# A rational-function layer in chunks of 512 tokens and steps of 128 units instead of 256 and 256

### What is the reference?

```python
def _moe2_ref(x, w_in, w_out, a, b):        # the last of three stages, the one that changes
    h = x @ w_in                            # (1536, 512) @ (512, 2048)
    h2 = h * h
    h3 = h2 * h
    P = a[0] + a[1] * h + a[2] * h2 + a[3] * h3
    Q = 1.0 + np.abs(b[0]) * np.abs(h) + np.abs(b[1]) * h2
    g = P / (Q + 1e-06)
    return (g @ w_out).astype(np.float32)   # (1536, 2048) @ (2048, 512)

def reference(**kwargs):
    ...
    attn_out = _attn_ref(**attn_kwargs)     # attention within clusters, 2 x 8 heads, 768 x 64
    x = np.ascontiguousarray(attn_out.transpose(0, 2, 1, 3)).reshape(B * S, H * D)
    x = _moe_ref(x=x, **moe_kwargs)         # 1536 tokens, 8 experts, top 1
    return _moe2_ref(x=x, **moe2_kwargs)
```

### What was edited?

The layer goes through three chunks of 512 tokens and, in each, sixteen steps of 128 units, so that a first product moves 512 tokens at once and a step still has 128 x 512 values. The four tiles of a chunk's result take banks 6, 7, 2 and 3, and the first products alternate between banks 0 and 1. YL lies in the same memory as YT, so that the low parts of a chunk's features are written over the features themselves (their high parts go to LX), and the results are later written over the low parts, from where they are scattered with the sorted token numbers. The layer's loops over chunks are unrolled. VectorE takes eight weight low parts between steps instead of six, and none ahead of the first. The last step is computed in two halves of 256 tokens, VectorE taking the low part, and the last second products are put in another order. (The lines of the diff that only follow from this are left out.)

```diff
@@ -22,7 +22,10 @@
 KD = DM // P
 CH = 256
 NCH = TOK // CH
-PAIRS = FF // CH
+LC = 512
+NLC = TOK // LC
+LT = LC // P
+STEPS = FF // P
...
+        with nc.sbuf_tensor("YL", [P, KD, TOK + CH], F32R) as YL:
+            pass
         YT = sb("YT", [P, KD, TOK + CH])
         slot1 = weight_slot(1)
         RAW, LOW, HIGH = zip(slot0, slot1)
...
-        XH = [sb(f"XH{i}", [P, KD, CH], F32R) for i in range(2)]
-        XL = [sb(f"XL{i}", [P, KD, CH], F32R) for i in range(2)]
+        with nc.sbuf_tensor("XH", [P, KD, CH], F32R) as XH, nc.sbuf_tensor("XL", [P, KD, CH], F32R) as XL:
+            pass
+        LX = [sb(f"LX{i}", [P, KD, LC], F32R) for i in range(2)]
...
-        OUT = sb("OUT", [P, 2, DM])
-        AH = sb("AH", [P, 2 * CH])
+        AH = sb("AH", [P, LC])
+        last_den = sb("last_den", [P, LC // 2])
+        U = [sb(f"U{i}", [P, LC]) for i in range(2)]
...
+        out_bank = tuple(PS[:, b, :] for b in (6, 7, 2, 3))
+        GH, GL = (x[:, :, :].rearrange("p (g a) t -> p g (a t)", a=2) for x in (HH, HL))
+        def own(x, c, k):
+            return x[:, k, c * LC:(c + 1) * LC]
+        def den_of(s, done=0):
+            if done:
+                return last_den[:, :]
+            return PS[:, 4 + s % 2, 0:LC // 2 if s == NLC * STEPS - 1 else LC]
+        parts = (slice(0, LC // 2), slice(LC // 2, LC))
+        def low_count(matrix, p):
+            order = (tuple((E, n) for n in range(5)) + ((E + 1, 0), (E + 1, 1), (E, 5), (E + 1, 2), (E, 6), (E + 1, 3), (E, 7), (E + 1, 4)))
+            return 8 * E + order.index((matrix, p)) + 1
...
-            def first_product(c, j, cpar, start):
-                s = PAIRS * c + j
+            def first_product(c, j, start):
+                s = STEPS * c + j
                 if j == 0 and not start:
-                    pe.wait_ge(yl_done, c)
-                if start:
-                    pe.wait_ge(w_low, 8 * E + (10 if j == 7 else j + 1))
-                if needed(s - 3):
-                    pe.wait_ge(w_done, s - 3)
-                if start and j == 0:
-                    pe.wait_ge(first_low, 1)
-                    hidden(PS[:, j % 4, :], j, 0, cpar, every[:2])
-                    pe.wait_ge(first_low, 2)
-                    hidden(PS[:, j % 4, :], j, 0, cpar, every[2:]).then_inc(g3_done, 1)
-                else:
-                    hidden(PS[:, j % 4, :], j, 0, cpar).then_inc(g3_done, 1)
+                    pe.wait_ge(yl_done, KD * c)
+                if start and j % 2 == 0:
+                    pe.wait_ge(w_low, low_count(E, j // 2))
+                if needed(s - 1):
+                    pe.wait_ge(w_done, s - 1)
+                for k in range(KD):
+                    if start and j == 0 and k % 2 == 0:
+                        pe.wait_ge(first_low, k // 2 + 1)
+                    m = slice(k * CH + (j % 2) * P, k * CH + (j % 2 + 1) * P)
+                    last = cut_products(PS[:, j % 2, :], HIGH[0][:, j // 2, m], LOW[0][:, j // 2, m], LX[(c + 1) % 2][:, k, :],
+                                        own(YL, c, k), k == 0, k == KD - 1)
+                last.then_inc(g3_done, 1)
+            def second_tile(c, j, t):
+                tok = slice(t * P, (t + 1) * P)
+                m = slice((j % 2) * DM, (j % 2 + 1) * DM)
+                last = cut_products(out_bank[t], GH[:, j % 4, tok], GL[:, j % 4, tok], HIGH[1][:, j // 2, m], LOW[1][:, j // 2, m],
+                                    j == 0, j == STEPS - 1)
+                if j == STEPS - 1 and t < LT - 1:
+                    last.then_inc(left_done, 1)
+                return last
             def second_product(c, j, start):
-                s = PAIRS * c + j
-                pe.wait_ge(gl_done, s + 1)
-                if start:
-                    if j < 5:
-                        pe.wait_ge(w_low, 8 * (E + 1) + (j if j < 2 else j + 1))
+                pe.wait_ge(gl_done, STEPS * c + j + 1)
+                if start and j % 2 == 0:
+                    if j < 10:
+                        pe.wait_ge(w_low, low_count(E + 1, j // 2))
                     else:
-                        pe.wait_ge(last_lows, j - 4)
-                for t in range(2):
-                    if j == 0 and needed(c):
-                        pe.wait_ge((o_act, o_dve)[t], c)
-                    if j == 0 and start:
+                        pe.wait_ge(last_lows, j // 2 - 4)
+                for t in range(LT):
+                    if j == 0 and c:
+                        pe.wait_ge((o_act, o_dve)[t % 2], 2 * (c - 1) + t // 2 + 1)
+                    if j == 0 and start and t < 2:
                         pe.wait_ge((y_dve, y_act)[t], total + 1)
-                    for f in range(2):
-                        g = 2 * (j % 4) + f
-                        tok = slice(t * P, (t + 1) * P)
-                        m = slice(f * DM, (f + 1) * DM)
-                        last = cut_products(PS[:, 6 + t, :], HH[:, g, tok], HL[:, g, tok], HIGH[1][:, j, m], LOW[1][:, j, m],
-                                            j == 0 and f == 0, j == PAIRS - 1 and f == 1)
-                    if isinstance(c, int) and c == NCH - 1 and j == PAIRS - 1 and t == 0:
-                        last.then_inc(left_done, 1)
+                    last = second_tile(c, j, t)
                 last.then_inc(g4_done, 1)
-            def layer_chunk(c, cpar, start=False):
-                for j in range(PAIRS):
-                    first_product(c, j, cpar, start)
+            total, = bounds(pe, E - 1, (1,))
+            for c in range(NLC):
+                for j in range(STEPS):
+                    first_product(c, j, c == 0)
                     if j >= LAG:
-                        second_product(c, j - LAG, start)
-                    elif not start:
-                        second_product(c - 1, PAIRS + j - LAG, False)
-            total, = bounds(pe, E - 1, (1,))
-            layer_chunk(0, 1, start=True)
-            layer_chunk(1, 0)
-            with pe.Fori(1, NCH // 2) as cp:
-                layer_chunk(2 * cp, 1)
-                layer_chunk(2 * cp + 1, 0)
-            for j in range(PAIRS - LAG, PAIRS):
-                second_product(NCH - 1, j, False)
+                        second_product(c, j - LAG, c == 0)
+                    elif c:
+                        second_product(c - 1, STEPS + j - LAG, c == 1)
+            for t in range(2):
+                for j in range(STEPS - LAG, STEPS - 1):
+                    pe.wait_ge(gl_done, STEPS * (NLC - 1) + j + 1)
+                    second_tile(NLC - 1, j, t)
+            second_tile(NLC - 1, STEPS - LAG, 2)
+            pe.wait_ge(end_lows, 1)
+            second_tile(NLC - 1, STEPS - 1, 0)
+            second_tile(NLC - 1, STEPS - 1, 1)
+            second_tile(NLC - 1, STEPS - LAG, 3)
+            second_tile(NLC - 1, STEPS - 2, 2)
+            pe.wait_ge(end_lows, 2)
+            second_tile(NLC - 1, STEPS - 1, 2)
+            second_tile(NLC - 1, STEPS - 2, 3)
+            second_tile(NLC - 1, STEPS - 1, 3).then_inc(g4_done, 1)
...
+            def cut_results(c, k):
+                if c >= 2:
+                    act.wait_ge(g3_done, STEPS * (c - 1))
+                nc.scalar.activation(LX[(c + 1) % 2][:, k, :], own(YT, c, k), ACT.Copy).then_inc(yh_done, 1)
+            def high(s, cols=slice(0, LC), done=0):
+                act.wait_ge(gg_done, s + 1 + done)
                 if needed(s - 3):
                     act.wait_ge(g4_done, s - 3)
-                nc.scalar.activation(HH[:, 2 * (j % 4):2 * (j % 4) + 2, :].rearrange("p a t -> p (a t)"), U[j % 2][:, :],
-                                     ACT.Copy).then_inc(gh_done, 1)
...
+                nc.scalar.activation(GH[:, s % 4, cols], U[s % 2][:, cols], ACT.Copy).then_inc(gh_done, 1)
+            def results(c, t):
+                act.wait_ge(left_done, (LT - 1) * c + t + 1)
+                nc.scalar.activation(own(YT, c, t), out_bank[t], ACT.Copy).then_inc(o_act, 1)
+            def magnitudes(s, cols=slice(0, LC)):
+                h = PS[:, s % 2, cols]
+                nc.scalar.activation(AH[:, cols], h, ACT.Abs).then_inc(ah_done, 1)
+                if needed(s - 1):
+                    act.wait_ge(gl_done, s - 1)
+                nc.scalar.activation(U[s % 2][:, cols], h, ACT.Identity, scale=minus_a[:, 3:4], bias=minus_a[:, 2:3]).then_inc(u_done, 1)
+            def denominators(s, cols=slice(0, LC), done=0):
+                act.wait_ge(ah_done, s + 1 + done)
+                nc.scalar.activation(den_of(s, done), AH[:, cols], ACT.Identity, scale=abs_b[:, 1:2], bias=abs_b[:, 0:1]).then_inc(t_done, 1)
+            def inverses(s, cols=slice(0, LC), done=0):
+                act.wait_ge(q_done, s + 1 + done)
+                nc.scalar.activation(R[s % 2][:, cols], den_of(s, done), ACT.Abs_reciprocal_sqrt, bias=one[:, :]).then_inc(root_done, 1)
+                act.wait_ge(root_done, s + 1 + done)
```

(212 more changed lines are left out.)

15 lines of the change are left out of this document (4 added, 11 removed).

### What does the profiler show before the change?

The page is one execution under the profiler, slowest core; times in us unless marked ns, Lnnn a source line. Parts: engine busy times, 40 slices in busy tenths (PEclk is TensorE's granted clock), DMA queues, the critical chain, the costliest instruction groups (busy, mean ns, idle before and its releaser), DMA issues.

```text
span 772.8 us, 15710 instructions
## 1 busy us (share of the span) xinstructions
PE 752.0 (97%) x5382; PEld 697.2 (90%) x5386; DVE 602.7 (78%) x1011; ACT 462.5 (60%) x887; POOL 374.2 (48%) x346
## 2 busy tenths in 40 slices
PE   8899999999999988999999999999999999999996
PEld 4799999999999866999999999989899999999995
DVE  5788888888888988675676765799977777778774
ACT  5778887788777871222212222468776767667672
POOL 3867767776566207654243542947232323223232
PEclk9999999999999997999999999999999999999999
DMA  9411112111140058367544676600000000000000
GB/s 260 115 32 32 41 32 49 31 31 41 31 153 1 1 201 308 100 228 247 203 160 158 223 248 207 229 1 1 1 28 1 28 1 27 1 0 27 0 27 27
DMA packets 70147, 68.27 MB, mean 88 GB/s; under 512 B 31704, under 2 KB 55128, under 8 KB 70112
## 3 DMA queue, kind: packets, MB, share of 16 engines
q1 hardware_dynamic: 67104, 60.31, 24.7%
q0 software_dynamic: 2080, 7.29, 2.5%
q10 hardware_dynamic: 928, 0.23, 0.1%
HBM read 56.99 MB, written 10.83 MB: 88 GB/s over the span
## 4 chain that ended last, share of the span: by engine, by line
PE 55%; issue 23%; POOL 9%; DVE 7%; ACT 3%; DMA 2%; POOLq 0%; SPq 0%; ACTq 0%; DVEq 0%
PE PS L430 8%; PE PS L563 8%; PE PS L565 7%; PE PS L564 7%; POOL HL L1012 6%; PE PS L404 4%; PE PS L405 4%; PE PS L389 4%; PE PS L390 4%; PE PS L371 3%; PE PS L413 2%; POOL xs_dram L984 2%; POOL out L1021 1%; PE PS L363 1%; PE PS L559 1%
## 5 line engine op out<-in xcount | busy, mean ns | idle before, releaser
L563 PE MATMUL PS<-XH,w_high 128*128 128x256 f32 x640 | 182.5, 285 | 1.5 <-DVE XL L1305 1.4
L565 PE MATMUL PS<-XH,w_low 128*128 128x256 f32 x640 | 182.3, 285 | 0.0
L564 PE MATMUL PS<-XL,w_high 128*128 128x256 f32 x640 | 182.3, 285 | 0.0
L913 POOL TENSOR_SCALAR w_high<-w_raw 128x1024 fp32r<-128x1024 f32 x80 | 105.1, 1335 | 94.6 <-DMA w_raw<-in_moe_w 80.3
L1012 POOL TENSOR_TENSOR HL<-U,HH 128x512 fp32r<-128x512 f32 x48 | 63.0, 1312 | 174.5 <-ACT HH L849 174.5
L563 PEld LDWEIGHTS PS<-XH,w_high 128*128 128x128 f32 x640 | 124.0, 194 | 4.7 <-DVE w_low L1135 2.3
L564 PEld LDWEIGHTS PS<-XL,w_high 128*128 128x128 f32 x640 | 124.0, 194 | 1.7
L565 PEld LDWEIGHTS PS<-XH,w_low 128*128 128x128 f32 x640 | 123.9, 194 | 0.0
L1151 DVE TENSOR_TENSOR PTL<-PS,PTH 128x384 fp32r<-128x384 f32 x192 | 98.0, 552 | 32.0 <-ACT PTH L734 31.6
L1135 DVE TENSOR_TENSOR w_low<-w_raw,w_high 128x1024 fp32r<-128x1024 f32 x77 | 110.5, 1462 | 1.3 <-issue 1.1
L734 ACT ACTIVATE PTH<-PS 128x384 fp32r<-128x384 f32 x192 | 83.6, 489 | 42.6 <-PE PS L430 41.9
(11 more groups left out here) (211 smaller groups left out, 1672.7 us busy)
## 6 DMA issues: line engine op xcount, KB each, us to landing
w_raw<-in_moe_w SPq DMA_DIRECT2D x64, 512.0 KB, 7.5
xs<-xs_dram SPq DMA_DIRECT2D x8, 578.0 KB, 3.8
w_raw<-in_moe_w_in SPq DMA_DIRECT2D x8, 512.0 KB, 7.7
w_raw<-in_moe_w_out SPq DMA_DIRECT2D x8, 512.0 KB, 6.1
QK<-in_q SPq DMA_DIRECT2D x16, 192.0 KB, 3.1
V<-in_v SPq DMA_DIRECT2D x16, 192.0 KB, 2.4
QK<-in_k SPq DMA_DIRECT2D x15, 192.0 KB, 3.3
x_dram<-XO SPq DMA_DIRECT2D x1, 1728.0 KB, 7.2
```

The costliest lines, as they stand in the source:

```text
L563: nc.tensor.matmul(o, wh, xh, start=first, stop=False)
L564: nc.tensor.matmul(o, wh, xl, start=False, stop=False)
L565: return nc.tensor.matmul(o, wl, xh, start=False, stop=last)
L913: return nc.gpsimd.tensor_scalar(HIGH[par][:, p, :], RAW[par][:, p, :], 1.0, 0.0, ALU.mult, ALU.add)
```

### What were the times without the change?

| what | value |
|---|---|
| time, median of 3 runs | 776.15 us (775.83 to 776.96) |
| span of the profiled execution | 772.8 us |
| PE busy | 752.0 us (97%) |
| DVE busy | 602.7 us (78%) |
| ACT busy | 462.5 us (60%) |
| POOL busy | 374.2 us (48%) |
| mean granted TensorE clock | 0.991 |

### Did it help?

New time over old: 1.0028, so close to no change.

| what | before | after |
|---|---|---|
| time, median of 9 runs | 775.35 us (774.44 to 776.96) | 777.46 us (776.79 to 780.06) |
| ratio, 95% interval | | 1.0028 (1.0018 to 1.0039) |
| span of the profiled execution | 772.8 us | 777.9 us |
| layer, first product to last step's first scalar operation | 493.84 to 755.72: 261.9 us | 497.43 to 758.68: 261.3 us |
| from there to the end of the span | 17.1 us | 19.2 us |

The change made the kernel 0.28% slower, 2.1 us. The profiled execution after was the slowest of its nine (780.06 us): it reached the layer 3.6 us later, and the stages ahead of the experts, whose work did not change, already account for 2.7 us of that (the first low part of a chunk of the experts starts at 300.3 us instead of 297.6; in the first 30 us the granted clock was 0.91 there and 1.00 in the trace before). The stages are therefore compared by their own lengths.

A forecast was written before the change was run, and what follows sets the result against it. The prediction took TensorE to bound the layer and summed -6.2 + 4.3 - 1.6 + 0.8 + 0.1 = -2.6 us to 773.5 us, between 770.3 and 778.0 us; faster 0.62, same 0.22, slower 0.16.

The forecast's parts named there:

- Wider first products save 6.2 us: Layer's first products on TensorE: 1152 matmuls of 256 columns become 576 of 512, 137.5 us become 131.3 us, 6.2 us less.
- Two banks make the third and fourth first product wait 4.3 us: Layer's start: these products wait for VectorE's polynomials of steps 0 and 1, 4.3 us, of which 1.6 us replace present waits.
- The backlog of VectorE in steps 4 to 7 costs 0.8 us: Steps 4 to 7: a piece of the next chunk's features comes on top of VectorE's 5.4 us step; 0.8 us added.
- other side: First 16 steps: VectorE's backlog stalls successive first products, 5 us more lost, 778.5 us; chance given for slower 0.16.
- GpSimd's first cuts, twice as wide, end just in time: Layer's start: GpSimd's first cuts, twice as wide, should end just in time; no term in the sum.
- The end costs 0.1 us: After the last step's first scalar operation: token halves shorten the chain, more tile products stand behind it; 0.1 us more.

### Why the change came out slower where a gain was forecast

The main cause, measured: in steps 4 to 7 of the first chunk VectorE cuts the next chunk's features (subtracts their high part to get the low part) right behind a weight's low part, so the cut, which has two SBUF operands, starts just after GpSimd has begun its own low part and waits until that ends. It takes 1.78 us instead of 0.69 us, VectorE's step 7.07 us against TensorE's 5.44 us, and with only two banks for the first products the backlog reaches TensorE: three waits, 4.1 us. With the two instructions exchanged and nothing else changed, the kernel took 773.40 us instead of 777.46 us, those waits fell to 0.3 us, and the change was faster than the kernel before (ratio 0.9971, interval 0.9959 to 0.9983).

Point by point, with what the forecast said:

- **Wider first products save 6.2 us.** Right and too small: a step is 5.44 us instead of 5.62 us, 8.6 us over 48 steps.
- **Two banks make the third and fourth first product wait 4.3 us, 1.6 us of which replace waits that were there.** Right: 1.51 and 2.27 us after the change, 4.3 us with the slower starts that follow each wait, and the 1.7 us of waits in the layer's course before are gone. With two banks put into the kernel before (and the change's masking of loaded loop bounds, which cost 0.1 us by the trace) the same two waits appeared (1.35 and 2.28 us) and it took 778.84 us instead of 775.08 us (ratio 1.0046, 1.0031 to 1.0061). By the trace that is 2.2 us; the interval of the times begins at 2.4 us, so a part of the 3.7 us is unexplained.
- **The backlog of VectorE in steps 4 to 7 costs 0.8 us.** This is the step that failed. It put 0.8 us on the backlog, with no row behind the figure, and left out that the cut can be held up by GpSimd. The four cuts measured 1.78 us each instead of 0.69 us, and the waits 4.1 us. The forecast named this loss as its other side (5 us more, 778.5 us), and the measured time came near that number, but it put the loss down to too much work for the slack; the exchange shows that the same work in another order has almost no wait. That the number came near was luck in part: the end's 2.5 us are in it too.
- **GpSimd's first cuts, twice as wide, end just in time.** Nearly, and not each time: TensorE waited 0.9 us for the second of them in the profiled execution. In two other traces of kernels with the same start of the layer it did not wait, in two it waited 0.5 and 0.9 us.
- **The end costs 0.1 us.** This term was mis-sized too: 2.5 us. From the last step's first scalar operation to the end of the span 19.2 us pass, against 17.1 us, and the time exceeds the span by 2.2 us in all nine executions, against 1.8 us in every recorded one of the kernel before. The last step is computed in two halves of 256 tokens. The second half's denominator, in SBUF, waited for GpSimd too (1.44 us where 256 columns in PSUM took 0.43 us); TensorE idled twice for 1.1 us; and seven tile products stood behind the second wait. Halves are not the whole of it: with the last step whole the kernel took 776.36 us. Its last result copy starts 11.5 us after the last step's first scalar operation, as in the kernel before, but 7.2 us more pass to the end of the span instead of 5.6 us. In that stretch four scatters are issued, 1.28 us apart, instead of two; that they make the difference is read from the trace and was not tried.

The sum by the traces: the waits in the layer's course are 3.8 + 4.1 + 0.9 us after and 1.7 us before, 7.1 us more. Counted from start to start, with the slower matmuls right behind a wait, TensorE lost 10.5 us after and 2.9 us before, 7.6 us more. So -8.6 + 7.6 + 2.5 = +1.5 us. By the lengths of the profiled layer and end and the time behind the span it is -0.6 + 2.1 + 0.4 = +1.9 us, and by the times +2.1 us (1.4 to 3.0 us); 0.4 us of the layer is not placed. The experts, whose code is nearly untouched, were 0.4 to 1.1 us longer in the traces with 512-token chunks (196.6 to 197.3 us from their first low part to the layer, against 196.2 us). The masking of their loaded loop bounds is not the reason, since the kernel before with that mask and two banks took 196.3 us there; the cause stays open.

Moving the denominators to SBUF to have four banks again was no way out: it gave VectorE three more instructions a step with two SBUF operands, which can wait for GpSimd (one took 2.85 us, another 2.91 us, instead of 0.69 us), and the kernel took 784.84 us. In its trace 10.4 us are waits and some 4.6 us are stretches at TensorE's lower clock behind them.

### What carries over to other kernels?

When banks or buffers are taken from a pipeline, look not only at the mean load of the engine behind them but at its longest steps, and price each instruction there by what runs beside it. Here it paid to put the shorter of two VectorE instructions with two SBUF operands first, right behind the instruction that releases GpSimd, so that the second had also started when GpSimd came (526.08 against 526.30 us). It is then GpSimd that waits, the engine that had lag to spare. A last chunk with more tiles has more scatters to issue: four instead of two here, 1.28 us apart.

### What did the runs show of the hardware?

- A VectorE instruction with two SBUF operands that comes while GpSimd runs a tensor_tensor or tensor_scalar ended 0.54 to 0.56 us after GpSimd's at 512 columns, whatever its kind: the cut took 1.78 us instead of 0.69 us, as tensor_tensor and as scalar_tensor_tensor alike. At 256 columns it ended 0.29 us after (763.37 against 763.08 us). The other way round GpSimd pays: 2.15 us instead of 1.54 us, or 1.29 us when VectorE has nothing of the kind beside it. The multiplication of the denominator with one operand in PSUM kept its 0.69 us beside GpSimd (530.96 us, while GpSimd ran from 530.46 to 531.95). The Trainium skill, SBUF — State Buffer, "Who interferes with whom", says that a VectorE instruction with two SBUF inputs contends with a GpSimd one that reads SBUF and that the order of issue decides which of them is blocked; the traces agree in both directions (1.78 us instead of 0.69 us on VectorE, 2.15 us instead of 1.29 us on GpSimd).
- Fp32r matmuls with a weight load each went 0.227 us apart at 512 columns and 0.119 us at 256, so two narrow ones cost 5% more than a wide one, at a granted clock of 1.00.
- TensorE's granted clock fell to the lower of its two levels (1.2 instead of 2.4 GHz) for about 3 us behind four waits of 1.9 to 2.3 us, and matmuls of 512 columns then went 0.43 us apart; behind the waits of 2.3 us in five other traces it stayed at 1.00.
- Indirect DMAs issued back to back on GpSimd came 1.28 us apart.
